# Mixture of experts: the halves of h are turned by DMA instead of by the matmul engine

**Profiler page.** The page is one execution under the profiler, slowest core; times in us unless marked ns, Lnnn a source line. Parts: engine busy times, 40 slices in busy tenths (PEclk is TensorE's granted clock), DMA queues, the critical chain, the costliest instruction groups (busy, mean ns, idle before and its releaser), DMA issues. The chain is left out here.

```text
span 1595.2 us, 26865 instructions
## 1 busy us (share of the span) xinstructions
PE 1462.8 (92%) x8305; PEld 786.8 (49%) x8306; DVE 815.0 (51%) x1427; ACT 583.2 (37%) x867; POOL 229.0 (14%) x328
## 2 busy tenths in 40 slices
PE   5887975599989899999959999999999999999998
PEld 4776764344444454555424444444444444444443
DVE  4888897776777766333333342525243434343323
ACT  2554543255444445343323232323232232323222
POOL 5755722011111122111100000000000000000000
PEclk9988887899999999999979999999999999999999
DMA  9585742444233331111110010101000000000000
GB/s 293 117 252 171 236 149 107 146 149 150 86 144 137 135 116 40 53 40 47 47 66 27 1 54 0 53 0 39 14 26 26 26 26 26 26 26 0 25 2 27
DMA packets 55561, 123.90 MB, mean 78 GB/s; under 512 B 4432, under 2 KB 20816, under 8 KB 53200
## 3 DMA queue, kind: packets, MB, share of 16 engines
q1 hardware_dynamic: 45904, 91.55, 17.4%
q0 software_dynamic: 9600, 31.63, 5.7%
HBM read 91.35 MB, written 31.81 MB: 77 GB/s over the span
## 5 line engine op out<-in xcount | busy, mean ns | idle before, releaser
L1585 PE MATMUL ps_o<-wo,act 128*128 128x512 f16 x1728 | 396.5, 379 | 0.9 <-DVE act L1718 0.9
L1572 PE MATMUL ps_hf<-yT,wi 128*128 (+1 forms) x1728 | 396.7, 379 | 0.0
L1713 DVE SCALAR_TENSOR_TENSOR act_f<-ps_hf,unit,sig 128x512 f32<-128x512 f32 x144 | 108.1, 750 | 376.7 <-ACT sig L1636 376.1
L1585 PEld LDWEIGHTS ps_o<-wo,act 128*128 128x128 f16 x1728 | 168.9, 98 | 205.3 <-DVE act L1718 1.9
L1572 PEld LDWEIGHTS ps_hf<-yT,wi 128*128 128x128 f16 x1728 | 167.9, 98 | 194.6 <-issue 0.3
L1294 PE MATMUL ps_he<-w,xT_e 128*128 x960 | 225.8, 394 | 25.8 <-ACT xT_e L1369 15.4
L1636 ACT ACTIVATE sig<-ps_hf,h_scale 128x512 f32<-128x512 f32 x144 | 99.0, 688 | 384.5 <-PE ps_hf L1572 384.5
L1323 PE MATMUL ps_ye<-w,hT_e 128*128 x960 | 213.7, 379 | 1.3 <-ACT hT_e L1341 1.3
L1294 PEld LDWEIGHTS ps_he<-w,xT_e 128*128 128x128 f16 x960 | 95.7, 101 | 150.7 <-issue 49.4
L1718 DVE TENSOR_TENSOR act<-act_f,act 128x512 f16<-128x512 f32 x144 | 99.7, 692 | 106.8 <-ACT act L1647 106.8
L1323 PEld LDWEIGHTS ps_ye<-w,hT_e 128*128 128x128 f16 x960 | 92.2, 98 | 105.6 <-issue 1.8
(11 more groups left out here) (218 smaller groups left out, 1293.8 us busy)
## 6 DMA issues: line engine op xcount, KB each, us to landing
raw<-in_moe_w SPq DMA_DIRECT2D x16, 2048.0 KB, 8.3
x_sb<-x_sorted POOLq DMA_DIRECT2D x44, 258.0 KB, 3.0
raw<-in_k SPq DMA_DIRECT2D x12, 768.0 KB, 9.5
raw<-in_v SPq DMA_DIRECT2D x12, 768.0 KB, 11.7
y_in<-y_rows SPq DMA_DIRECT2D x9, 1024.0 KB, 4.8
out<-o_sb SPq DMA_DIRECT2D x9, 1024.0 KB, 3.8
w<-in_q SPq DMA_DIRECT2D x8, 640.0 KB, 8.8
w<-in_q SPq DMA_DIRECT2D x8, 512.0 KB, 9.8
```

What stands on the lines that cost most here:

```text
L1572: mm = m.matmul(ps_h[:, f % 2, :], t.wi16[:, wh, c, f * P:(f + 1) * P], yT[:, par, (2 * c + yh) * GROUP:(2 * c + yh + 1) * GROUP] if isins ...
L1585: mm = m.matmul(ps_o[:, j, :], act16[ah][f % 2][:, j * P:(j + 1) * P], t.wo16[:, wh, f, :], start=(f == 0 and ah + wh == 0), stop=(f == FC ...
L1713: v.scalar_tensor_tensor(act_f[f % 2][:], ps_h[:, f % 2, :], unit[:, b:b + 1], sig[f % 2][:], ALU.mult, ALU.mult).then_inc(act_done, 1)
```

**Starting point.**

| | before |
|---|---|
| time, median of 3 | 1596.38 us |
| the profiled execution's own time | 1596.96 us |
| its span | 1595.2 us |
| PE busy over the span | 1462.8 us (92%) |
| DVE, ACT, POOL busy | 815.0, 583.2, 229.0 us |
| first product (L1294): PE busy / idle before it | 225.8 / 25.8 us, 15.4 of it ended by ACT's copy L1369 |
| second product (L1323): PE busy / idle before it | 213.7 / 1.3 us |
| DVE low half of h (L1433), x40 | 49.0 us |
| ACT copy of the turned h (L1341), x40 | 40.1 us |

**Computes.**

```python
def _moe_ref(x, w_gate, w_output_gate, w1, w2) -> np.ndarray:   # N, D, E, F = 4608, 512, 8, 1024
...
    for e in range(E):
        mask = e_idx == e
        if not mask.any():
            continue
        h = np.maximum(x[mask] @ w1[e], 0.0)
        ye = h @ w2[e]
        out[mask] = gate_w[mask, None] * eom[mask, e, None] * ye
    return out.astype(np.float32)
```

**Modification.** The halves of h are no longer turned by PE. ACT issues one transposing DMA per tile that reads both halves from SBUF (128 x 2048 float16, 512 KB) and writes one of two buffers hT in SBUF; the second product waits for that DMA. The buffer h_sb goes: relu is written back in place in PSUM, and the two halves are formed from there. The high half of the next tile waits until the DMA has read the buffer of the halves, which stays single. On DVE the scales of x move ahead of the weight work, and the low halves of w2 move to the end of the step.

```diff
@@ -1149,15 +1149,13 @@
     xscale = sb("xscale", [P, 1])
     xinv = sb("xinv", [P, 1])
     x16 = sb("x16", [P, 2, DM], F16)
-    xT = [sb(f"xT_e{u}", [P, KC * 2 * P], F16) for u in range(2)]
-    h_sb = sb("h_sb", [P, F])
+    xT = [sb(f"xT_e{u}", [P, 2 * KC * P], F16) for u in range(2)]
     h16 = sb("h16", [P, 2, F], F16)
-    hT = sb("hT_e", [P, FC * 2 * P], F16)
+    hT = [sb(f"hT_e{u}", [P, 2 * FC * P], F16) for u in range(2)]
     y_sb = sb("y_sb", [P, DM])
     ps_x = psum("ps_xe", [P, KC * 2 * P], F16)
     ps_h = psum("ps_he", [P, 2, 2, 512])
-    ps_t = psum("ps_te", [P, FC * 2 * P], F16)
     ps_y = psum("ps_ye", [P, 512])
     to_ready = sem("e_to_ready")
@@ -1287,7 +1284,7 @@
             if past is None and alive(m, u, past, 0):
                 pe.wait_ge(t.wsplit_done, need)
                 pe.wait_ge(xT_ready, m + 1)
-                wait(pe, h_ready, 2 * (m - 1))
+                wait(pe, hlow_done, m - 1)
                 for half in range(2):
                     for c in range(KC):
                         for wh, xh in ((0, 0), (0, 1), (1, 0)):
@@ -1304,23 +1301,14 @@
                         to = (2 * c + h) * P
                         mm = m_.transpose(ps_x[:, to:to + P], x16[:, h, c * P:(c + 1) * P], t.ident16[:])
                 mm.then_inc(xT_ps, 1)
-            if alive(m, u, past, -1):
-                n = m - 1
-                pe.wait_ge(hlow_done, n + 1)
-                wait(pe, hT_ready, n)
-                for c in range(FC):
-                    for h in range(2):
-                        to = (2 * c + h) * P
-                        mm = m_.transpose(ps_t[:, to:to + P], h16[:, h, c * P:(c + 1) * P], t.ident16[:])
-                mm.then_inc(hT_ps, 1)
             if alive(m, u, past, -2):
                 n = m - 2
                 pe.wait_ge(t.wsplit_done, need2 + 1)
-                pe.wait_ge(hT_ready, n + 1)
+                pe.wait_ge(hT_in[u], 16 * i)
                 wait(pe, y_ready, n)
                 for c in range(FC):
                     for wh, hh in ((0, 0), (0, 1), (1, 0)):
-                        mm = m_.matmul(ps_y[:, :], hT[:, (2 * c + hh) * P:(2 * c + hh + 1) * P],
+                        mm = m_.matmul(ps_y[:, :], hT[u][:, (hh * FC + c) * P:(hh * FC + c + 1) * P],
                                        t.w2_16[:, bass.ds(at2 + (wh * W_LEN + c * DM), 512)],
                                        start=(c == 0 and wh + hh == 0), stop=(c == FC - 1 and wh == 1))
                 mm.then_inc(y_ps, 1)
@@ -1334,11 +1322,13 @@
         def step(i, u, past):
             m = 2 * i + u
-            if alive(m, u, past, -2):
-                n = m - 2
-                act.wait_ge(hT_ps, n + 1)
-                wait(act, y_ps, n + 1)
-                a.copy(hT[:].bitcast(F32), ps_t[:].bitcast(F32)).then_inc(hT_ready, 1)
+            if alive(m, u, past, -1):
+                n = m - 1
+                act.wait_ge(hlow_done, n + 1)
+                wait(act, y_ps, n)
+                act.sem_inc(passed, 1)
+                act.dma_start(hT[1 - u][:].rearrange("p (c s) -> p c s", s=P), h16[:].rearrange("p a f -> p (a f)"),
+                              transpose=True).then_inc(hT_in[1 - u], 16)
             if past is None and steps(m, -1):
                 j = act.value_load(t.split_job[0:1, bass.ds(m - 1, 1)], min_val=0, max_val=E)
@@ -1357,20 +1347,17 @@
                 act.sem_inc(passed, 1)
             if past is None and alive(m, u, past, 0):
                 for half in range(2):
-                    r = slice(half * 512, (half + 1) * 512)
                     act.wait_ge(h_ps, 2 * m + half + 1)
-                    if half == 0:
-                        wait(act, hlow_done, m)
-                        act.sem_inc(passed, 1)
-                    a.activation(h_sb[:, r], ps_h[:, u, half, :], ACT.Relu, scale=DOWN).then_inc(h_ready, 1)
+                    a.activation(ps_h[:, u, half, :], ps_h[:, u, half, :], ACT.Relu, scale=DOWN).then_inc(h_ready, 1)
             if past is None and alive(m, u, past, 1):
                 act.wait_ge(xT_ps, m + 2)
                 wait(act, h_ps, 2 * m)
                 a.copy(xT[1 - u][:].bitcast(F32), ps_x[:].bitcast(F32)).then_inc(xT_ready, 1)
             if past is None and alive(m, u, past, 0):
                 act.wait_ge(h_ready, 2 * m + 2)
-                wait(act, hT_ps, m)
-                a.copy(h16[:, 0, :], h_sb[:]).then_inc(hhigh_done, 1)
+                wait(act, hT_in[1 - u], 16 * (i + u))
+                act.sem_inc(passed, 1)
+                a.copy(h16[:, 0, :], ps_h[:, u, :, :].rearrange("p a f -> p (a f)")).then_inc(hhigh_done, 1)
             if past is None and alive(m, u, past, 2):
                 n = m + 2
                 act.wait_ge(xscale_done, n + 1)
@@ -1394,13 +1381,22 @@
                 wait(dve, y_out, 16 * n)
                 v.tensor_scalar(y_sb[:], ps_y[:], t.factor[:, bass.ds(n, 1)], t.w_unit[:, bass.ds(e, 1)],
                                 ALU.mult, ALU.mult).then_inc(y_ready, 1)
-            if past is None and steps(m, -1):
-
-                j = dve.value_load(t.split_job[0:1, bass.ds(m - 1, 1)], min_val=0, max_val=E)
-                with dve.If(j < E):
-                    to = dve.value_load(t.split_to[0:1, bass.ds(m - 1, 1)], min_val=0, max_val=(SLOTS - 1) * SLOT_LEN)
-                    low_halves(t, dve, v, j, to, 1)
-                dve.sem_inc(passed, 1)
+            if past is None and alive(m, u, past, 2):
...
             if past is None and alive(m, u, past, 0):
                 dve.wait_ge(hhigh_done, m + 1)
-                v.tensor_tensor(h16[:, 1, :], h_sb[:], h16[:, 0, :], ALU.subtract).then_inc(hlow_done, 1)
+                v.tensor_tensor(h16[:, 1, :], ps_h[:, u, :, :].rearrange("p a f -> p (a f)"), h16[:, 0, :],
+                                ALU.subtract).then_inc(hlow_done, 1)
             if past is None and alive(m, u, past, 2):
                 dve.wait_ge(xhigh_done, m + 3)
                 v.scalar_tensor_tensor(x16[:, 1, :], x_sb[u][:, 0:DM], xscale[:, 0:1], x16[:, 0, :],
                                        ALU.mult, ALU.subtract).then_inc(xlow_done, 1)
+            if past is None and steps(m, -1):
+
+                j = dve.value_load(t.split_job[0:1, bass.ds(m - 1, 1)], min_val=0, max_val=E)
+                with dve.If(j < E):
+                    to = dve.value_load(t.split_to[0:1, bass.ds(m - 1, 1)], min_val=0, max_val=(SLOTS - 1) * SLOT_LEN)
+                    low_halves(t, dve, v, j, to, 1)
+                dve.sem_inc(passed, 1)
             if isinstance(m, int) and m == -1:
                 low_halves(t, dve, v, 0, 0, 1)
```

More of the change, by code:

```diff
@@ L1173, in experts @@
     hlow_done = sem("e_hlow_done")
-    hT_ps = sem("e_hT_ps")
-    hT_ready = sem("e_hT_ready")
+    hT_in = [sem(f"e_hT_in{u}") for u in range(2)]
     y_ps = sem("e_y_ps")
@@ L1430, in step @@
                 dve.sem_inc(xscale_done, 1)
+            if past is None and steps(m):
+                j = dve.value_load(t.max_job[0:1, bass.ds(m, 1)], min_val=0, max_val=E)
+                with dve.If(j < E):
+                    largest_by_partition(t, dve, v, j)
+                dve.sem_inc(passed, 1)
+                j = dve.value_load(t.split_job[0:1, bass.ds(m, 1)], min_val=0, max_val=E)
+                with dve.If(j < E):
+                    to = dve.value_load(t.split_to[0:1, bass.ds(m, 1)], min_val=0, max_val=(SLOTS - 1) * SLOT_LEN)
+                    weight_scales(t, dve, v, j)
+                    low_halves(t, dve, v, j, to, 0)
+                dve.sem_inc(passed, 1)
             if past is None and alive(m, u, past, 0):
                 dve.wait_ge(hhigh_done, m + 1)
-                v.tensor_tensor(h16[:, 1, :], h_sb[:], h16[:, 0, :], ALU.subtract).then_inc(hlow_done, 1)
+                v.tensor_tensor(h16[:, 1, :], ps_h[:, u, :, :].rearrange("p a f -> p (a f)"), h16[:, 0, :],
+                                ALU.subtract).then_inc(hlow_done, 1)
             if past is None and alive(m, u, past, 2):
```

**After the run.** New time over old: 1.0396, so slower.

The changed kernel takes 1657.61 us (median of 4 runs, 1652.37 to 1659.15), against 1593.2 us for the kernel before in the same four-run comparison. The ratio is 1.0396, interval 1.0347 to 1.0445: 64 us slower. The profiled execution has a span of 1657.4 us.

The account below looks back on a forecast made before the run. The prediction took PE (the matmul engine) to bound the experts' stage: 1596 us less 42 for turning h, with some 4 us given back where the DMA meets weight loads, gave 1558 us, range 1540 to 1650.

Parts of the forecast that it names:

- PE bounds the stage, so 42.4 us less on PE is 42.4 us less time: Experts' stage: PE is the bound, so dropping 16 transposes of h, 1.06 us a tile over 40 tiles, saves nearly 42.4 us.
- the forecast's period of 12.3 us: Experts' stage: a tile's PE work of about 12.3 us, products plus turns of x and h, falling to about 11.3 us.
- ACT only loses a copy that is not on the path: Experts' stage, ACT: it loses the copy out of PSUM, which is not on the path; no size given.
- The DMA is hidden up to about 9 us by the single buffer: Second product's 512 KB transposing DMA per tile: hidden to about 9 us; each microsecond beyond costs about 40 us in all.
- The forecast's way to the slow side: Transposing DMA much slower than copying: at 13 us a tile, period 15.3 us, time about 1715 us; slower had chance 0.35.
- The chance of 0.35 for a slower kernel: Whole kernel: chance 0.35 of slower, beside 0.58 faster and 0.07 no change; strongest way there was slow turning.

**Why the prediction was wrong.**

**The main cause.** The time rose by 64 us, not fell by 38, because issuing the transposing DMA holds ACT, and in the steps in which ACT also splits the next expert's weights into halves, ACT's queue is on PE's path. With the DMAs taken out and the rest of the change left in, the kernel took 1603.6 instead of 1657.6 us, so the DMAs cost 54 us. That the issue is what holds ACT is read from the traces: ahead of the six splits of w2 that follow a load of w1, ACT was idle for 9.5 to 10.7 us where the issue took 6.6 to 8.0 us (five times), for 4.1 us where it took 1.5 us, and for 2.5 to 2.7 us with the DMAs taken out. Added over these six, the time from the load of w1 to the split of w2 was 55.6 us, against 16.0 us with the DMAs taken out, so about 40 of the 54 us arise there. Only 3.6 us of ACT's casts waited for a landing. A hold of ACT by 5.55 us of copies a step, put in place of the DMAs, brought the kernel from 1603.6 to 1666.3 us with no transposing DMA at all; put into the kernel before, it cost 79 us. These two runs show that a held ACT can cost this much, not how large the DMA's own hold is, for the copies held ACT about twice as long in all as the issues did.

**PE bounds the stage, so 42.4 us less on PE is 42.4 us less time: held in part.** Where no weights are split the period fell from 11.70 to 10.8 us a tile, as argued (0.9 us, for the 1.06 us that the transposes of h were said to take; the forecast's period of 12.3 us was added up from records that overlap). With weight work it was wrong. Without the DMA, and with the work on DVE in the order of before, the cycle of an expert's weights took 42.0 us, against 41.1 us in the kernel before, and the whole kernel gained 16 us (1576.8 against 1592.5). All of that came behind the last split: from the last low half of the weights to the last second product, 17 tiles, it was 175.7 instead of 191.6 us. PE's 47.3 us busy of 50 in the earlier stretch misled: the weights' own cycle (the loads, the maximum, the split on ACT and the low halves on DVE) set the length of those steps, and PE mostly filled them: from the load of w2 to the next split of w1 it was 23.7 us with and without PE's turning of h (by the median of the experts with three tiles). In the changed kernel two legs of this cycle are longer. From the load of w1 to the split of w2 it is 10.3 us by the median, against 3.4 before and 2.7 with the DMAs taken out; from there to the load of w2 it is 13.6 us, against 6.8 before and 13.5 with the DMAs taken out. The first is ACT's issue, the second DVE's order: with the DMAs in and the order of before they are 9.8 and 6.8 us.

**ACT only loses a copy that is not on the path: this step failed, and it is the main one.** The forecast counted the DMA's bytes and its landing, and nothing for its issue. The issue took longer than the 1.0 us copy that it replaced: 1.3 us at best, and 6.6 to 8.0 us in five of the six steps in which it came right behind a load of w1, and there ACT's next work began 1.5 to 1.8 us after its end. Then come 3.9 us of split, the relu and the copy of x that PE waits for. The idle time before the first product grew from 25.8 to 65.6 us.

**The DMA is hidden up to about 9 us by the single buffer: not contradicted, and not what mattered.** It landed in 5.3 us by the median (4.3 to 13.9), and casts waited 3.6 us in all. For the transfer the Trainium skill ("DMA: Bandwidth & Descriptors", on latency and other measured facts) has 261 GB/s where the middle dimension is not contiguous and 350 to 400 GB/s where it is, by which 512 KB would be an estimated 2 us or less. No run here shows the transfer by itself; the best landing, 4.3 us with an issue of 1.3 us or more in it, doesn't contradict that. The forecast's way to the slow side was a slow transfer, at 13 us a tile; it was not that. The chance of 0.35 for a slower kernel rested on that mechanism above all, so it is no credit to the forecast.

**The moved blocks on DVE were left out of the sum.** Without the DMA the new order (scales of x ahead of the weight work, low halves of w2 at the end of the step) cost 27 us (1603.6 against 1576.8): the low halves of w2 waited 4.8 us behind other work, and with them the eviction of y and the next load. With the DMA from ACT, going back to the order of before gave 25 us. With ACT held by copies in place of the DMA the order made no difference (1666.3 and 1664.8). So the two causes are not independent, and their shares depend on each other.

**The sum by these runs:** 16 us gained by less turning on PE, 27 us lost by the order, 54 us lost by the DMAs: 65 us, against 64 measured. The terms are differences of successive kernels, so they close by construction; taken in the other sequence the DMAs cost 56 us (1632.8 against 1576.8) and the order 25 us.

**What the clock adds.** PE's gaps came with a lower granted clock, 0.86 instead of 0.97 between 340 and 390 us, and the two products were busy for 26 us more for the same matmuls. This is inside the figures above. With ACT held by copies in the kernel before, and nothing else changed, the granted clock of that stretch was 0.90 and the two products were busy for 455.0 instead of 439.5 us; so gaps on PE alone bring such a loss, but no run separates it from the gaps themselves.

**What stays open.** With the DMA issued from SyncE 41 us came back, but in DVE's order of before only 15 us (1632.8 to 1617.4), and there the transposes still cost 41 us over the same kernel without them (1576.8). In that kernel ACT's casts waited 33.2 us for the landing and the weight maximum 26.3 us for the load. So a cost of the landing, or of the traffic beside the weight loads, is not excluded once the issue is off ACT. Whether a SyncE loop that keeps the loads free of the transposes would do better was not tried.

**What to carry to other kernels.**

Give a DMA three prices: its bytes, its landing, and the time for which it holds the queue that issues it; the third falls on the engine's next work, and was longest here right behind a load of weights (6.6 to 8.0 us in five of six, against 1.3 to 3.2 us elsewhere). Before an engine gets it, look at the steps in which this engine has the most to do, not at its mean busy share (ACT was at 37%). And a high busy share of PE doesn't show that PE sets the pace of a step: compare the step's length with that of a step without the other work, and follow the cycle of the loads and the work that frees their buffers.

**What was not expected of the hardware.**

- The issue of one transposing DMA of 512 KB took 1.33 to 8.03 us of ACT's queue, against 0.37 us on SyncE for a plain load of 2 MB. In the kernel that issued it from SyncE, the same transposing DMA took 1.7 to 5.8 us of that queue. In the 7.41 us issue a weight load of 2 MB was in flight; in another step right behind such a load the issue took 1.5 us, and why is not known. The Trainium skill ("DMA: Bandwidth & Descriptors", on issuing engines not being separate DMA queues) says that the time which a sequencer takes to start a DMA is usually small relative to the DMA itself; for this transposing DMA the trace does not agree, with a median issue of 2.0 us in a median landing of 5.3 us.
- The turning itself was fast enough: 4.3 us at best from issue to landing for 512 KB, where the plain gather of 258 KB took 4.3 us by the median in the same stage (3.0 us before).
